# Experts in units of 32 rows over four column tiles, gathered by four units

### What is the reference?

```python
skip_score = x @ w_skip
do_compute = skip_score > 0
out = x.copy()
xc = x[do_compute]
logits = xc @ w_gate                      # 8 experts
e_idx = np.argmax(logits, axis=1)
...
for e in range(E):
    mask = e_idx == e
    h = np.maximum(xc[mask] @ w1[e], 0.0)            # 384 -> 1024
    y[mask] = gate_w[mask, None] * (h @ w2[e])       # 1024 -> 384
out[do_compute] = xc + y
```

### What was edited?

The weights w1 and w2 are laid out on the host so that a partition's place in the array matches the transposes of 32 by 32 blocks. A row list is now cut into units of 32 rows, with at least two per expert, and four units (a quad, which may span experts) are gathered, kept and scattered together. Nothing is transposed on TensorE any more: VectorE transposes blocks of 32 by 32 of the gathered rows (four instructions for a unit) and of the hidden layer (one for a unit). Each layer of a unit has the 32 rows as stationary columns and the weights as moving data, with the output features divided over four column tiles of 32. ScalarE copies the turned rows, applies the whole relu, and copies the second layer's four parts to SBUF. The copy of the gathered rows moves from VectorE to GpSimd. The hidden tile in PSUM, the turned hidden tile and the second layer's tile exist once each.

```diff
@@ -301,14 +302,20 @@
     ex = sb("ex", [P, E])
     esum = sb("esum", [P, 1])
     gate = sb("gate", [P, 1])
-    xgT = sb("xgT", [P, KT, P])
-    hT = tt[:].rearrange("p n t -> p (n t)")[:, 0:FT * P].rearrange("p (f c) -> p f c", f=FT)
+
+
+    FQ, DQ = g_["FE"] // 4, DM // 4
+    ring = sb("ring", [P, 4, KT * H2])
+    xuT = sb("xuT", [P, KT * H2])
+    hr = sig[:, 1, 0:FQ]
+    hT = tt[:].rearrange("p n t -> p (n t)")[:, 0:FQ]
+    yb = sb("yb", [P, DM])
     yv = sig[:, 0, :]
 
     ps = psum("ps", [P, 8, 512])
     ps_a = ps[:, 0:4]
     ps_m = [ps[:, 4 + i] for i in range(4)]
-    ps_h = [ps[:, i] for i in range(4)]
+    ps_h = ps[:, 0, 0:FQ]
     ps_y = ps[:, 4]
     ps_x = ps[:, 7]
 
...
+        return eng.value_load(endi[0:1, e:e + 1], min_val=2 * (e + 1), max_val=MAXU)
+
+    def count_of_quads(eng):
+        return eng.value_load(quads[0:1, 0:1], min_val=E // 2, max_val=MAXQ)
 
     block = ctx.enter_context(nc.Block())
 
...
@@ -469,9 +475,9 @@
 
         pool.wait_ge(rows_ready, 1)
         nc.gpsimd.indirect_dma_start(
-            tile_ids[:, :], None, lists_d.rearrange("(r c) o -> r (c o)", c=P),
+            unit_ids[:, :], None, lists_d.rearrange("(r c) o -> r (c o)", c=H2),
             bass.IndirectOffsetOnAxis(ap=row[:, 0:1], axis=0),
-            bounds_check=E * NT - 1, oob_is_err=False).then_inc(scattered, 16)
+            bounds_check=LISTS // H2 - 1, oob_is_err=False).then_inc(scattered, 16)
         pool.wait_ge(ey_used, 1)
         copies = pool.alloc_register("copies")
         pool.reg_mov(copies, 1)
@@ -491,29 +497,33 @@
                 xg[:, :], None, x2_d[:, :], bass.IndirectOffsetOnAxis(ap=idx_g[:, 0:1], axis=0),
                 bounds_check=last_free, oob_is_err=False).then_inc(x_in, 16)
 
+        def keep_rows(t, nth):
+            pool.wait_ge(x_in, 16 * nth)
+            nc.gpsimd.tensor_copy(xres[:, bass.ds(t, 1), :].rearrange("p o d -> p (o d)"), xg[:]).then_inc(x_kept, 1)
+
         gather(0)
-        pool.wait_ge(x_turned, 1)
+        keep_rows(0, 1)
+        pool.wait_ge(ring_ready, 4)
         pool.wait_ge(x_kept, 1)
         gather(1)
         for t in range(TT):
             pool.wait_ge(out_saved[t], 16 * Q)
-        start = 0
-        for e in range(E):
-            end = bound(pool, e)
-            with pool.Fori(start, end) as j:
-                pool.wait_ge(x_turned, j + 2)
-                pool.wait_ge(x_kept, j + 2)
-                gather(j + 2)
-                pool.wait_ge(scattered, 16 * j + 16)
-                nc.gpsimd.tensor_copy(idx_s[:], ids[:, bass.ds(j, 1)]).then_inc(idx_ready, 1)
-                pool.wait_ge(ey_used, j + 2)
-                copied()
-                nc.gpsimd.indirect_dma_start(
-                    out[:, :], bass.IndirectOffsetOnAxis(ap=idx_s[:, 0:1], axis=0), yv, None,
-                    bounds_check=last_token, oob_is_err=False).then_inc(scattered, 16)
-            start = end
-        pool.wait_ge(scattered, 16 * start + 16)
-        pool.wait_ge(x_in, 16 * start + 32)
+        pool.wait_ge(bounds_ready, 1)
+        n = count_of_quads(pool)
+        with pool.Fori(0, n) as j:
+            keep_rows(j + 1, j + 2)
+            pool.wait_ge(ring_ready, 4 * j + 8)
+            pool.wait_ge(x_kept, j + 2)
+            gather(j + 2)
+            pool.wait_ge(scattered, 16 * j + 16)
+            nc.gpsimd.tensor_copy(idx_s[:], ids[:, bass.ds(j, 1)]).then_inc(idx_ready, 1)
+            pool.wait_ge(ey_used, j + 2)
+            copied()
+            nc.gpsimd.indirect_dma_start(
+                out[:, :], bass.IndirectOffsetOnAxis(ap=idx_s[:, 0:1], axis=0), yv, None,
+                bounds_check=last_token, oob_is_err=False).then_inc(scattered, 16)
+        pool.wait_ge(scattered, 16 * n + 16)
+        pool.wait_ge(x_in, 16 * n + 32)
 
     @block.sync
     def _(sp):
...
@@ -765,59 +775,72 @@
             if (stage, q) == ("norm", 0):
                 units_of_y1()
 
-        dve.wait_ge(tile_consts, 3)
-        link(nc.vector.tensor_tensor(more[:], counts[:, NT, :].unsqueeze(2).to_broadcast([P, E, NT]),
-                                     steps[:].unsqueeze(1).to_broadcast([P, E, NT]), ALU.is_gt))
-        link(nc.vector.reduce_sum(ntile[:], more[:], axis=AX.X))
-        link(nc.vector.tensor_scalar(ntile[:], ntile[:], 1.0, None, ALU.max))
-        link(nc.vector.tensor_tensor_scan(ends[:], ones[:, 0:E], ntile[:], 0.0, ALU.mult, ALU.add))
+        dve.wait_ge(unit_consts, 1)
+
+        link(nc.vector.tensor_scalar(nunit_i[:], counts[:, NT, :], H2 - 1.0, None, ALU.add))
+        link(nc.vector.tensor_scalar(nunit_i[:], nunit_i[:], H2.bit_length() - 1, None, ALU.logical_shift_right))
+        link(nc.vector.tensor_scalar(nunit[:], nunit_i[:], 2.0, None, ALU.max))
+        link(nc.vector.tensor_tensor_scan(ends[:], ones[:, 0:E], nunit[:], 0.0, ALU.mult, ALU.add))
+        nc.vector.tensor_scalar(left_out[:], nunit[:], -1.0, 1.0 * NU, ALU.mult, ALU.add)
+        link(nc.vector.tensor_scalar(behind[:], ends[:], unit[:, 0:1], None, ALU.is_le))
+        link(nc.vector.tensor_tensor(behind[:], behind[:], left_out[:], ALU.mult))
+        link(nc.vector.reduce_sum(rowf[:], behind[:, 0:E - 1], axis=AX.X))
+        nc.vector.tensor_scalar(row[:], rowf[:], unit[:, 0:1], None, ALU.add).then_inc(rows_ready, 1)
+
         nc.vector.tensor_copy(endi[:], ends[:])
-        link(nc.vector.tensor_tensor(starts[:], ends[:], ntile[:], ALU.subtract))
-
-        link(nc.vector.tensor_scalar(mine[:], starts[:], tile[:, 0:1], None, ALU.is_le))
-        link(nc.vector.tensor_scalar(mine2[:], ends[:], tile[:, 0:1], None, ALU.is_gt))
-        link(nc.vector.tensor_tensor(mine[:], mine[:], mine2[:], ALU.mult))
-        link(nc.vector.tensor_tensor(mine2[:], first[:], starts[:], ALU.subtract))
-        link(nc.vector.tensor_tensor(mine[:], mine[:], mine2[:], ALU.mult))
-        link(nc.vector.reduce_sum(rowf[:], mine[:], axis=AX.X))
-        nc.vector.tensor_copy(row[:], rowf[:]).then_inc(rows_ready, 1)
+        link(nc.vector.tensor_scalar(quads[:], ends[:, E - 1:E], 3.0, None, ALU.add))
+        link(nc.vector.tensor_scalar(quads[:], quads[:], 2, None, ALU.logical_shift_right))
+        nc.vector.tensor_scalar(endi[:, E - 1:E], quads[:], 2, None, ALU.logical_shift_left).then_inc(bounds_ready, 1)
 
         dve.wait_ge(scattered, 16)
-        nc.vector.tensor_copy(tile_idf[:], tile_ids[:]).then_inc(idf_ready, 1)
+        nc.vector.tensor_copy(unit_idf[:], unit_ids[:]).then_inc(idf_ready, 1)
         dve.wait_ge(ids_turned, 1)
-        nc.vector.tensor_copy(ids[:], ps_y[:, 0:P]).then_inc(ey_used, 1)
-
-        def keep_rows(t, nth):
-            dve.wait_ge(x_in, 16 * nth)
-            nc.vector.tensor_copy(xres[:, bass.ds(t, 1), :].rearrange("p o d -> p (o d)"), xg[:]).then_inc(x_kept, 1)
-
-        keep_rows(0, 1)
-        start = 0
-        for e in range(E):
-            end = bound(dve, e)
-            with dve.Fori(start, end) as j:
-                mine_j = xres[:, bass.ds(j, 1), :].rearrange("p o d -> p (o d)")
-                dve.wait_ge(x_kept, j + 1)
-                nc.vector.tensor_reduce(nmax[:], mine_j[:, DM + 1:XW], axis=AX.X, op=ALU.max, negate=True)\
-                    .then_inc(max_ready, 1)
-                for fp in (1, 3):
-                    dve.wait_ge(h_done, 4 * j + fp + 1)
-                    nc.vector.tensor_scalar(hT[:, 2 * fp:2 * fp + 2, :].rearrange("p a c -> p (a c)"),
-                                            ps_h[fp][:, 0:2 * P], 0.0, None, ALU.max).then_inc(h_dve, 1)
-                keep_rows(j + 1, j + 2)
-
-                dve.wait_ge(sum_ready, j + 1)
-                nc.vector.tensor_scalar(gate[:], esum[:], EPS_SUM, None, ALU.add).then_inc(gate_step, 1)
-                dve.wait_ge(gate_step, 2 * j + 1)
-                nc.vector.reciprocal(gate[:], gate[:]).then_inc(gate_step, 1)
-                dve.wait_ge(ey_done, j + 1)
-                dve.wait_ge(scattered, 16 * j + 16)
-                dve.wait_ge(gate_step, 2 * j + 2)
-                nc.vector.scalar_tensor_tensor(
-                    out=yv, in0=ps_y[:, 0:DM], scalar=gate[:, 0:1], in1=mine_j[:, 0:DM],
-                    op0=ALU.mult, op1=ALU.add)\
-                    .then_inc(ey_used, 1)
-            start = end
+        nc.vector.tensor_copy(ids[:], ps_y[:, 0:H2]).then_inc(ey_used, 1)
+
+        def split(s):
+
+            own_rows = slice(H2 * s, H2 * (s + 1))
+            for k in range(4):
+                last = nc.vector.transpose(ring[H2 * k:H2 * (k + 1), s, :], xg[own_rows, DQ * k:DQ * (k + 1)])
+            last.then_inc(ring_ready, 1)
+
+        def turn_hidden(nth):
+
+            dve.wait_ge(h_act, nth)
+            nc.vector.transpose(hT, hr).then_inc(ht_ready, 1)
+
+        dve.wait_ge(x_in, 16)
+        for s in range(4):
+            split(s)
+        turn_hidden(1)
+        dve.wait_ge(bounds_ready, 1)
+        n = count_of_quads(dve)
+        with dve.Fori(0, n) as j:
```

(215 more changed lines are left out.)

### Where does the old version spend its time?

One profiled execution on the slowest core, in us unless ns is written; L12 is line 12 of the kernel. 1 busy time (PEld: TensorE's weight loads), 2 busy tenths in 40 slices (PEclk: granted clock), 3 DMA queues, 4 the chain that ended last, 5 costly groups with the idle time before them and its releaser, 6 DMA issues.

```text
span 952.5 us, 23043 instructions
## 1 busy us (share of the span) xinstructions
PE 925.1 (97%) x10101; PEld 622.2 (65%) x10101; DVE 450.6 (47%) x1077; ACT 161.0 (17%) x331; POOL 104.9 (11%) x137
## 2 busy tenths in 40 slices
PE   5989999999999999999999999999999999999995
PEld 4955665665666666566666655665555687788874
DVE  8968655765768567626744772221112121121111
ACT  3221211221121131022102211210110121111110
POOL 2010100101011010101011000001001222222221
PEclk9999999999999999999999999999999999999998
DMA  8830022004100500330050001003900125542300
GB/s 351 339 118 0 28 79 89 27 3 150 43 2 10 184 3 1 61 133 2 1 174 20 2 1 51 2 2 64 382 2 18 54 94 199 202 162 60 137 27 29
DMA packets 30300, 78.77 MB, mean 83 GB/s; under 512 B 4072, under 2 KB 20120, under 8 KB 29312
## 3 DMA queue, kind: packets, MB, share of 16 engines
q1 hardware_dynamic: 20112, 61.46, 18.5%
q10 hardware_dynamic: 6912, 9.55, 2.9%
q0 software_dynamic: 3184, 6.39, 2.3%
HBM read 65.34 MB, written 13.00 MB: 82 GB/s over the span
## 4 chain that ended last, share of the span: by engine, by line
PE 93%; DVE 4%; DMA 1%; issue 1%; ACT 0%; SPq 0%; POOL 0%; POOLq 0%; DVEq 0%
PE ps L1133 21%; PE ps L1120 20%; PE ps L1109 20%; PE ps L1187 10%; PE ps L1199 9%; PE ps L1021 2%; PE ps L958 2%; PE ps L1035 1%; PE ps L1050 1%; PE ps L1063 1%; PE ps L991 1%; PE ps L1003 1%; DVE arena L665 1%; DVE arena L663 1%; PE ps L1172 1%; PE ps L1093 1%
## 5 line engine op out<-in xcount | busy, mean ns | idle before, releaser
L1109 PE MATMUL ps<-xT,shared 128*128 128x384 f32 x576 | 203.9, 490 | 0.7 <-ACT xT L888 0.7
L1120 PE MATMUL ps<-xT,shared 128*128 128x384 f32 x576 | 204.5, 491 | 0.0
L1133 PE MATMUL ps<-wo,prod 128*128 128x393 f32 x576 | 199.8, 498 | 0.0
L718 DVE TENSOR_TENSOR prod<-sig,ps 128x384 f32<-128x384 f32 x96 | 53.1, 553 | 237.1 <-PE ps L1120 236.5
L1133 PEld LDWEIGHTS ps<-wo,prod 128*128 128x128 f32 x576 | 106.7, 190 | 74.4 <-issue 0.6
L1109 PEld LDWEIGHTS ps<-xT,shared 128*128 128x128 f32 x576 | 107.4, 190 | 72.1 <-issue 0.8
L1120 PEld LDWEIGHTS ps<-xT,shared 128*128 128x128 f32 x576 | 107.0, 190 | 70.2
L1187 PEld LDWEIGHTS ps<-xgT,arena 128*128 128x128 f32 x816 | 93.7, 192 | 5.1 <-ACT xgT L916 0.8
L1187 PE MATMUL ps<-xgT,arena 128*128 128x128 f32 x816 | 94.0, 275 | 0.6 <-ACT xgT L916 0.6
L893 ACT ACTIVATE sig<-ps 128x384 f32<-128x384 f32 x96 | 47.2, 491 | 279.4 <-PE ps L1109 279.4
L1199 PE MATMUL ps<-arena,tt 128*128 128x384 f32 x272 | 90.5, 486 | 0.0
(11 more groups left out here) (171 smaller groups left out, 683.4 us busy)
## 6 DMA issues: line engine op xcount, KB each, us to landing
arena<-in_moe_w SPq DMA_DIRECT2D x16, 1536.0 KB, 10.8
arena<-in_kq SPq DMA_DIRECT2D x7, 1536.0 KB, 9.8
x_scratch<-x ACTq DMA_DIRECT2D x24, 196.5 KB, 3.3
arena<-in_kn SPq DMA_DIRECT2D x8, 576.0 KB, 3.9
shared<-in_v SPq DMA_DIRECT2D x8, 576.0 KB, 11.5
arena<-in_kr SPq DMA_DIRECT2D x8, 576.0 KB, 5.8
out<-x ACTq DMA_DIRECT2D x24, 192.0 KB, 4.4
prod<-in_turned_moe_w_out SPq DMA_DIRECT2D x1, 2304.0 KB, 13.4
```

Source lines behind the costliest of these rows:

```text
L718: nc.vector.tensor_tensor(prod[:, f, :], sig[:, f % 2, :], ps_m[3 - f % 2][:, 0:CT], ALU.mult)\
L1109: last = nc.tensor.matmul(ps_m[f % 2][:, 0:CT], wg[:, a, f * P:(f + 1) * P], xT[:, a, :], start=(a == 0), stop=(a == KT - 1))
L1120: last = nc.tensor.matmul(ps_m[3 - f % 2][:, 0:CT], wv[:, a, f * P:(f + 1) * P], xT[:, a, :], start=(a == 0), stop=(a == KT - 1))
L1133: last = nc.tensor.matmul(ps_m[t][:, 0:XW], prod[:, a, t * P:(t + 1) * P], wo[:, a, :], start=(a == 0), stop=(a == NF - 1))
```

### How fast was the old version?

| | |
|---|---|
| median of three runs | 956.29 us (956.23 to 956.91) |
| span of the profiled execution | 952.5 us |
| PE (TensorE) busy | 925.1 us, 97% |
| DVE (VectorE) busy | 450.6 us, 47% |
| ACT (ScalarE) busy | 161.0 us, 17% |
| POOL (GpSimd) busy | 104.9 us, 11% |
| PE's share of the chain of work that ended last | 93% |
| of it, first layer of the experts (L1187) and second (L1199) | 10% and 9% |
| DVE busy between 760 and 920 us | 30.6 of 160 us |
| ACT busy between 760 and 920 us | 24.4 of 160 us |
| granted TensorE clock between 0 and 920 us | 1.00 of full speed in every stretch looked at |
| gathers of 128 rows, scatters of 128 rows | 19 and 17 |
| bytes moved by the queue of the gathers, scatters and lists | 6.39 MB |

### What was predicted before the run?

The prediction took TensorE to bound the expert stage: 186 us before, less 171 for 14 quads and 7 of start, 8 us gained, up to 18 with cheaper transposes. It forecast 945 us, range 927 to 965, with 0.70 for faster.

### Faster or slower?

Change in run time: -1.8%.

The changed kernel takes 939.59 us (median of four runs, 936.74 to 941.33) against 956.60 us for the kernel before measured beside it (956.23 to 958.94). The ratio is 0.982, with a 95% interval of 0.980 to 0.984: the change makes the kernel 17 us faster. That is 1.8%, small, but far outside the spread of the runs of either kernel. The profiled execution has a span of 936.6 us, against 952.5.

The account below looks back on a forecast made before the run.

Parts of the forecast that it names:

- The forecast's own sum: Expert stage: 186 us before, less 171 for the new quads and 7 of longer start, so 8 us gained.
- better case of 18 us: Expert stage: up to 18 us gained instead of 8 if VectorE's transposes cost less than estimated.
- The number of quads: Expert stage: about 1560 tokens from queue bytes, half a unit lost per expert, so 53 units, 14 quads instead of 17 tiles.
- The tile before: Expert stage before the change: TensorE takes a 128-row tile every 10.95 us, 17 of them 186 us.
- The rate of the column tiles: TensorE's two expert layers: 83 to 88 ns per 384 columns side by side, 2.65 to 2.8 us per unit.
- The rival: Second layer: 96-column records with weight loads run at 27 ns, not 20, adding 25 us: 965 us; chance of slower 0.24.
- VectorE as the one that holds TensorE up: Expert loop: eight row transposes (2.5 us) precede a hidden transpose in two of four units; TensorE waits 1.1 and 0.5 us.
- the forecast of 12.2 us: Expert loop: a quad takes about 12.2 us including TensorE's waits, so 14 quads take 171 us.
- The start: Expert stage's start: first rows need 5 us of transposes before the second gather is asked for, some 7 us.
- the estimate: VectorE's block transposes, from 208 ns for 32 columns and 1912 for 1024: 0.32 us for 96 columns, 0.59 for 256.

### Why was the prediction right, and where it was off?

Forecast were 945 us, between 927 and 965, and faster; measured were 939.6 us, against 956.6 for the kernel before. The forecast's own sum gave 8 us gained, which is 948 us; the 945 leans towards its better case of 18 us, by an amount that it does not work out. The main cause of the gain is the padding that is no longer computed: 52 units of 32 rows (13 quads) instead of 17 tiles of 128. It is shown by the changed kernel with its experts padded to whole tiles of 128 rows again, which took 980.3 us: 40 us more than the changed kernel beside it (940.4) and 22 us more than the kernel before (958.2). The new form as such costs time, and only the missing rows pay for it.

- **The number of quads was mis-sized.** From the bytes of the gather and scatter queue the prediction took some 1560 tokens, added half a unit per expert, and came to 53 units and so 14 quads. The reference's routing gives 1553 tokens in 52 units, and the kernel computed 13 quads; one quad is 12.3 us. The method was sound, but 53 lies one above a multiple of four, so one unit more or less decides about a whole quad. This is the step that did most to put the forecast too high. The tile before was taken as 10.95 us from one interval; all intervals together give 10.85, which is 1.7 us over 17 tiles the other way.
- **The rate of the column tiles was right.** The prediction reckoned 2.65 to 2.8 us per unit from one existing stream of four column tiles; a unit that nothing holds up takes 2.76 us. (The full-width pitch that it took as 331 ns is 333 by the trace, 5.33 us over 16 records, which changes nothing.) The rival, a weight load per short record that slows the second layer to 27 ns a record, did not come: it is 22.5 ns.
- **VectorE as the one that holds TensorE up was right, its size only partly.** Forecast were waits of 1.1 and 0.5 us in two of four units and a quad of 12.2 us, the low end of what these terms add up to (12.2 to 12.8). The transposes are shorter than estimated (0.28 us for 32 rows of 96 against 0.32, 0.45 us for 256 columns against 0.59), so an undisturbed quad has one wait of about 0.5 us and takes 11.75 us. With three of four row transposes left out in the loop, the mean quad went from 12.4 to 11.3 us and the kernel from 940.4 to 924.8 us.
- **That the mean quad of 12.30 us agrees with the forecast of 12.2 is luck.** The 0.55 us above 11.75, 6.6 us over twelve quads, comes from experts that end inside a quad, which the forecast did not have: with whole tiles per expert the mean was 11.77 us. Four quads in which an expert ends were 0.4 us longer, 1.7 us together. Two quads whose gathers stood behind a weight load were 1.3 and 3.5 us longer. In the worse one, 15.25 us long, a gather issued 1.8 us behind a weight load needed 7.0 us instead of 2.2, TensorE waited 2.3 us and the clock was 0.86 of full speed over the next 12 us. That the weights are what delays the gather is read from the order of the two; no run took the weight loads away.
- **The start was right in size, its mechanism only in part.** Forecast were some 7 us more, since the second gather is asked for behind 5 us of transposes. From the first rows' landing to the first scatter it took 21.5 us instead of 14.1, of which 1.45 is the longer quad. A buffer of its own for the first gather, so that the second is asked for at once, brought this to 18.05 us. In that run TensorE did not wait for the second gather and its clock stayed at 1.00, where it was 0.85 and then 0.95 over the first 18 us of the changed kernel's stage; the forecast had the wait but not the clock. About 4 us of the longer start stay open.
- Not forecast was that the part ahead of the experts ended 3.5 us later in the profile. Five profiles of kernels that share this part end it between 749.8 and 754.5 us, so this is variation.

The sum of the prediction, 186 - 171 - 7 = 8 us gained, becomes with the measured terms 184.4 - 159.9 - 6.0 = 18.5 us (13 quads of 12.30 us, and of the 7.4 us of the start the 6.0 that the quads do not already hold). The profiles differ by 15.9 us, since the dense part of the changed kernel's ran 3.2 us longer and its end 0.6 shorter.

The Trainium skill, page "TensorEngine Tiling (Array Packing)", section "PSUM Bottleneck", says that tiling speeds TensorE up but not the copies out of PSUM, which can become the limit. Here those copies fit, by the trace: 1.00 us of ScalarE's time in a unit of 2.76, and TensorE waited for them once, 1.2 us, in the last unit. The limit is VectorE's work on either side of the products, 2.26 us of row transposes ahead of a 0.45 us hidden transpose.

### What carries over to other kernels?

Where groups have sizes known only at run time, compare the padding taken away with what a smaller unit costs each remaining row: here 24% fewer tiles paid for a block of 128 rows that took 0.9 to 1.6 us longer than the 10.85 of a tile. When the forecast hangs on a number that is rounded up, say on which side of the step it falls, since one step can be worth more than all other terms. And when a small helper operation stands ahead of the one that the bottleneck waits for, its place in the engine's order matters more than the engine's busy share: VectorE was only a little over half busy in the expert stage and still held TensorE up.

### What did the runs show of the hardware?

Four column tiles of 32 ran short float32 records at nearly the packed full rate even at 96 columns: 22.5 ns per record, with a weight load each, against 21 by the full-width pitch. A transpose of 32 by 32 blocks on VectorE took 0.28 us for 32 partitions of 96 numbers and 0.45 us for 128 partitions of 256; the same operation took 1.91 us for 1024, written through a permuted view, so a column cost 1.1 ns here, and 1.7 ns in the transposes from which the estimate was made. A gather of 128 rows of 1572 bytes landed 2.2 us after its issue when no weights moved, and 5.9 and 7.0 us after it when 3 MB had been asked for 5.3 and 1.8 us before. A wait of TensorE of 2.31 us, in a stretch in which it was busy 4.65 of 6 us, was followed by 12 us at a mean granted clock of 0.86, and one of 2.27 us in another profile likewise; after a wait of 1.76 us at the same place in the kernel the clock stayed at 1.00.
